# Small operations in another order: key lows, weight lows and a strided addition

## The edit

Three edits. GpSimd makes the low part of head 0's key ahead of the low part of the projection (`projL`), where it came behind it. GpSimd's weight lows 1 and 2 wait until VectorE's shift 0 and shift 1 are done. VectorE's addition on a head's six row sums reads and writes them in a strided order (columns 0, 3, 1, 4, 2, 5) where it took them one after the other.

```diff
+        def turned_pair(ap):
+            return ap.rearrange("p (a b) -> p b a", b=HALF)
...
             nc.gpsimd.tensor_copy(projH[:], proj2[:]).then_inc(s_proj, 1)
             pool.wait_ge(s_proj, 2)
-            nc.gpsimd.tensor_tensor(projL[:], proj2[:], projH[:].bitcast(F32), ALU.subtract).then_inc(s_proj, 1)
-            pool.wait_ge(s_proj, 3)
             pool.wait_ge(s_turned, 16)
             nc.gpsimd.tensor_copy(TOPH[0:D, 0], turned[0:D]).then_inc(s_first_key, 1)
             pool.wait_ge(s_first_key, 1)
             nc.gpsimd.tensor_tensor(KM[0:D, 0], turned[0:D], TOPH[0:D, 0].bitcast(F32), ALU.subtract).then_inc(s_first_key, 1)
             pool.wait_ge(s_first_key, 2)
+            nc.gpsimd.tensor_tensor(projL[:], proj2[:], projH[:].bitcast(F32), ALU.subtract).then_inc(s_proj, 1)
+            pool.wait_ge(s_proj, 3)
             pool.wait_ge(s_top, 2)
             split_v(0)
...
             row_scale(0)
+            pool.wait_ge(s_shift, 1)
             low(1)
             row_scale(1)
+            pool.wait_ge(s_shift, 2)
             low(2)
             low(3)
             low(4)
...
-                        nc.vector.tensor_scalar(einv[:, st], esum[:, st], 1e-9, None, ALU.add).then_inc(s_inv, 1)
+                        nc.vector.tensor_scalar(turned_pair(einv[:, st]), turned_pair(esum[:, st]), 1e-9, None, ALU.add).then_inc(s_inv, 1)
```

## The computation

```python
# attention: B=2, H=8, S=768, D=64, 6 hash bits
mask = q_bucket[..., :, None] == k_bucket[..., None, :]    # buckets: signs of q @ proj, k @ proj
scores = np.where(mask, scale * (q @ k.T), -1e9)
attn = softmax(scores)                                     # the row's sum + 1e-9
x = attn @ v                                               # laid out as (B, S, H*D)
# first block
mixed = real(fft(fft(x, axis=1), axis=2))
u = x + mixed
un = (u - mean(u)) / sqrt(var(u) + 1e-6)
x = u + relu(un @ w_ch1) @ w_ch2
# second block
theta = x @ w_theta
y = w_tok_r @ (x * cos(theta)) + w_tok_i @ (x * sin(theta))
u = x + y
out = u + relu(u @ w_ch)
```

## Where the time went without the edit

| what | value |
|---|---|
| time, median of 3 runs | 720.42 us (718.0 to 720.54) |
| the profiled execution: its own time, its span | 718.1 us, 716.2 us |
| PE busy | 704.2 us, 98% |
| DVE busy | 406.7 us, 57% |
| ACT busy | 342.6 us, 48% |
| POOL busy | 329.7 us, 46% |
| the chain that ended last | PE 90%, DVE 6%, POOL 2%, issue 2% |
| granted TensorE clock, mean | 1.0 of full speed |

### One profiled run, no edit

How to read it: one execution, slowest core, us unless ns; L and a number is a source line. 1 busy time by engine, 2 the same in 40 slices (tenths; PEclk the granted TensorE clock), 3 DMA queues, 4 the chain that set the end, 5 groups by cost and what they waited for, 6 DMA issues and landing times.

```text
span 716.2 us, 10759 instructions
## 1 busy us (share of the span) xinstructions
PE 704.2 (98%) x3746; PEld 603.7 (84%) x3746; DVE 406.7 (57%) x828; ACT 342.6 (48%) x694; POOL 329.7 (46%) x295
## 2 busy tenths in 40 slices
PE   7999999999999999999999999999999999999998
PEld 4999999999999888888888888888888888888876
DVE  7999998999899578333121221212425457744443
ACT  5999999999999555232111111111232433232111
POOL 6788888889979679553000000110053655211100
PEclk9999999999999999999999999999999999999999
DMA  6544464446332123220000001110012120000002
GB/s 184 125 126 112 121 164 110 113 121 169 85 87 79 45 60 104 76 89 28 0 1 1 0 1 45 33 49 0 1 49 85 45 67 15 7 24 16 16 30 88
DMA packets 39508, 45.97 MB, mean 64 GB/s; under 512 B 15546, under 2 KB 26936, under 8 KB 39456
## 3 DMA queue, kind: packets, MB, share of 16 engines
q1 hardware_dynamic: 36016, 41.16, 20.3%
q0 software_dynamic: 3296, 4.09, 2.5%
q10 hardware_dynamic: 144, 0.05, 0.0%
HBM read 29.23 MB, written 3.15 MB: 45 GB/s over the span
## 4 chain that ended last, share of the span: by engine, by line
PE 90%; DVE 6%; POOL 2%; issue 2%; ACT 0%; DMA 0%; POOLq 0%; ACTq 0%; DVEq 0%
PE PS L1030 21%; PE PS L1032 21%; PE PS L1031 21%; PE PS L1123 7%; PE PS L1167 4%; PE PS L1168 4%; PE PS L1186 4%; PE PS L1187 4%; DVE negmax L1417 2%; DVE ETL L1426 1%; PE PS L1278 1%; PE PS L1134 1%; PE PS L1203 1%; DMA const<-in_projb_dram 0%; DVE bias L1419 0%
## 5 line engine op out<-in xcount | busy, mean ns | idle before, releaser
L1575 DVE SCALAR_TENSOR_TENSOR HL<-PS,HH 128x512 fp32r<-128x512 f32 x48 | 33.1, 690 | 154.5 <-ACT HH L1016 154.5
L1016 ACT ACTIVATE HH<-PS 128x512 fp32r<-128x512 f32 x48 | 28.7, 598 | 183.0 <-PE PS L1032 183.0
L898 ACT ACTIVATE E<-PS,bias,factor 128x768 f32<-128x768 f32 x96 | 95.5, 994 | 13.1 <-DVE factor L1420 7.0
L1417 DVE TENSOR_REDUCE negmax<-PS 128x1 f32<-128x768 f32 x96 | 90.9, 947 | 12.4 <-PE PS L1168 12.2
L1426 DVE TENSOR_TENSOR ETL<-PS,ETH 128x384 fp32r<-128x384 f32 x192 | 97.1, 547 | 1.2 <-ACT ETH L891 1.2
L891 ACT ACTIVATE ETH<-PS 128x384 fp32r<-128x384 f32 x192 | 83.3, 487 | 1.5
L1123 PE MATMUL PS<-ident,E 128*128 128x128 f32 x576 | 79.2, 272 | 0.3
L1030 PE MATMUL PS<-UTH,W 128*128 128x512 f32 x192 | 75.7, 394 | 0.0
L1032 PE MATMUL PS<-UTH,W 128*128 128x512 f32 x192 | 74.8, 390 | 0.0
L1032 PE MATMUL PS<-W2H,HL 128*128 128x512 f32 x192 | 74.7, 389 | 0.0
L1031 PE MATMUL PS<-UTL,W 128*128 128x512 f32 x192 | 74.7, 389 | 0.0
(11 more groups left out here) (205 smaller groups left out, 1552.0 us busy)
## 6 DMA issues: line engine op xcount, KB each, us to landing
RAW<-in_moe_w_ch_dram SPq DMA_DIRECT2D x32, 256.0 KB, 2.7
QK<-in_qk_dram SPq DMA_DIRECT2D x16, 384.0 KB, 4.4
VR<-in_v_dram SPq DMA_DIRECT2D x16, 192.0 KB, 2.7
out_dram<-fin SPq DMA_DIRECT2D x12, 256.0 KB, 2.0
QM<-TOPH SPq DMA_DIRECT2D x15, 192.0 KB, 2.8
KM<-TOPL SPq DMA_DIRECT2D x15, 192.0 KB, 3.1
TOPL<-QM SPq DMA_DIRECT2D x15, 192.0 KB, 2.7
TOPH<-TOPH SPq DMA_DIRECT2D x15, 192.0 KB, 3.0
```

The costliest lines, as they stand in the source:

```text
L898: nc.scalar.activation(E[:, tile % NE, :], s_bank(tile)[:, 0:S], ACT.Exp, bias=bias[:, t:t + 1], scale=factor[:, t:t + 1], accum_out=esum[ ...
L1417: nc.vector.tensor_reduce(negmax[:, t:t + 1], s_bank(tile)[:, 0:S], AX_X, ALU.max, negate=True).then_inc(s_max, 1)
```

## A guess before measuring

The prediction took TensorE, busy for 98% of the span, to bound the kernel. From 720.42 us it took 1.65 us (passage), 0.05 us (start) and 0 (strided addition), giving 718.7 us, range 716.4 to 720.6 us.

## On the chip

About level: a run takes 0.33% less time than it did.

| | before | after |
|---|---|---|
| time, median of 10 runs | 719.97 us (718.0 to 720.54) | 716.26 us (715.9 to 718.99) |
| ratio after to before | | 0.9967 (95% interval 0.9954 to 0.998) |
| the profiled execution: its own time, its span | 718.1 us, 716.2 us | 718.99 us, 717.2 us |
| mean granted TensorE clock of that execution | 1.0 | 0.995 |

The kernel became faster by 0.33% by the ratio (0.2 to 0.46%), 2.4 us of 720. The execution of the changed kernel that was profiled took 718.99 us, the longest of its ten, so the spans must not be set against each other: its first 20 us ran otherwise.

A forecast was written before the change was run, and what follows sets the result against it.

The forecast's parts named there:

- Each shift falls from 1.2 to about 0.16 us because GpSimd's weight low runs beside it: Passage to the MLP: with the lows waiting, VectorE's two shifts take about 0.16 us each, 1.05 us less, twice.
- Of the 2.1 us, TensorE's own work lets 1.65 us through: Before the transposes at 265.63 us: TensorE idles 1.66 us, so no more than about 1.65 us can come back.
- The weight lows stay ahead of TensorE: Passage to the MLP: GpSimd's weight lows wait a fraction of a microsecond, yet should be ahead of TensorE.
- way to a slower kernel: First MLP products: late weight lows and update stall TensorE, 721.4 us; slower by over 0.5% had chance 0.03.
- The key's low part comes up to 1 us sooner, 0.05 us of it lasts: Start: the swap on GpSimd starts tile 0 up to about 1 us sooner; VectorE's queue leaves 0.05 us.
- The strided addition spares the rare held-up one, behind matmuls that hide it: 0: VectorE's addition on six sums: strided order spares the rare held-up one (585 against 160 ns), hidden by matmuls: 0.
- 720.42 - 1.65 - 0.05 = 718.7 us, range from 716.4 us: Whole kernel: starting time less the passage's 1.65 us and the start's 0.05 us; range 716.4 to 720.6 us.
- The size of the change, 1.7 us: Whole kernel: from 720.42 to 718.7 us, a change of 0.24%, about as large as the earlier times' scatter.

## Afterwards

### Why the prediction was right about the passage, and which of its terms missed

The main cause of the measured gain is at the passage to the MLP: two shifts of 128x2 numbers on VectorE were held for a whole weight low of GpSimd, and TensorE waited for what stands behind them. Holding two weight lows back until the shifts are done took each shift from 1.25 and 1.21 us to 0.16 us. With the two waits alone the kernel took 716.92 us against 718.51 us (0.9975, interval 0.9965 to 0.9985), which is within the interval of the whole change: 0.9967 (0.9954 to 0.998) when it was first measured, 0.9976 (0.9965 to 0.9987) when it was measured again. The key's low part put first, alone, gave 1.0004 (0.9995 to 1.0014), and the strided addition, alone, 1.0002 (0.9991 to 1.0013).

The prediction's steps one by one:

- *Each shift falls from 1.2 to about 0.16 us because GpSimd's weight low runs beside it.* Right. The shifts took 0.16 us, and with only the second one protected the first kept its 1.25 us. The page "SBUF — State Buffer" of the Trainium skill, section "Who interferes with whom", says that a VectorE instruction with two SBUF inputs contends with a GpSimd instruction that reads SBUF, and that the one issued second is blocked until the first is done. The traces agree: in the kernel with only the second shift protected, the low began at 259.78 us and the first shift at 259.83 us, and they ended at 261.06 and 261.08 us.
- *Of the 2.1 us, TensorE's own work lets 1.65 us through.* The mechanism is right, and the size a little small. From the first matmul of the second batch's cosine part to the first MLP matmul it took 9.69 us before, 7.83 us after and 8.62 us with only the second wait: 1.86 us in two steps of 1.07 and 0.79 us. The term was read as TensorE's idle time behind the end of the last matmul (263.70 us and 0.28 us). But the matmuls ahead of it start 0.12 us apart, though each takes 0.28 us, so the next could have started 0.16 us before that end. That makes 1.81 us; the last 0.05 us are the stretch from the transposes to the MLP, 6.21 us before and 6.16 us after.
- *The weight lows stay ahead of TensorE.* True for the lows themselves: in the trace no matmul at the passage or in the first 20 us of the MLP waits for one. But in the whole change they meet VectorE's update about 4 us into the MLP, and the update takes 2.92 us, where it takes 1.63 us with the waits alone. TensorE then waits 0.16 us for a hidden row's low part, a product comes 0.32 us later, and at the last matmul 0.43 us of the gain are gone. The prediction had late lows and updates at the first MLP products only as its way to a slower kernel, with the whole 1.65 us lost and 1 us added; in its sum the term stands at nothing. With the waits alone the loss is not there.
- *The key's low part comes up to 1 us sooner, 0.05 us of it lasts.* The first half missed: it came 0.20 us sooner with the full clock in the whole change, and 0.40 us sooner in the one profiled execution with this edit alone. The 1.04 us of the projection's low part was itself a hold by VectorE's two-input operation (in its new place it takes 0.28 us). With it out of the way the hold fell on the copy of the key, which went from 0.82 us to 1.40 and 1.50 us in two executions; in the third the key's transfer landed only behind that VectorE operation, and the copy took 0.82 us again. The second half was right: nothing measurable lasted (1.0004, 0.9995 to 1.0014), as VectorE's own queue sets tile 0's maximum.
- *The strided addition spares the rare held-up one, behind matmuls that hide it: 0.* The 0 is right and the reason is not: nothing is spared. With this edit alone median and maximum of the duration stay (160 and 585 ns before, 163 and 592 ns), and five of the sixteen additions are held in either order, so the hold isn't rare either. That matmuls would hide a freed addition was never put to a test, so the number came out by luck. Of this the page "VectorE: DVE Perf Modes" of the Trainium skill, section "What auto-detection actually checks", says that a one-input operation in SBUF takes the mode with two ports if the outermost dimensions that are not 1 of input and output are both even or equal. By that rule the strided pattern keeps the mode, since its outermost dimension is 3 on both sides; the unchanged holds agree.
- *720.42 - 1.65 - 0.05 = 718.7 us, range from 716.4 us.* By the ratio, 0.9967 of 720.42 us, the result is 718.0 us and in the range; the median by itself, 716.26 us, is 0.14 us below it. What failed there is the base of the sum, 720.42 us. The runs of either kernel fall in two groups some 2 us apart, and that base, a median of three runs, is one of the upper group. When the change was first measured, 7 of 10 runs of the kernel before were at 719.76 us or above, and 3 of 10 of the changed one at 718.18 us or above. Compared within a group the change is 718.17 to 716.22 us and 720.12 to 718.42 us, so 1.95 and 1.7 us. Measured again, the groups gave 1.61 and 1.80 us, and the shares were alike (4 of 17 and 3 of 12). So the 3.7 us between the first medians is most likely the change and an uneven mixture; the counts are small, and for the first ten runs of the kernel before the clock isn't on record, so their groups are told by time alone.
- *The size of the change, 1.7 us.* It agrees with the 1.6 to 1.95 us within the groups, in part by luck. From the first matmul of the cosine part to the last matmul of the kernel it is 450.38 us before, 448.55 us with the two waits alone (1.83 us less) and 448.95 and 448.94 us in two executions of the whole change (1.43 and 1.44 us less): the passage gave 0.21 us more than its term, and the 0.43 us of the loss in the MLP were not in the sum. What is left between 1.43 us and the groups' numbers is of the size by which executions at the full clock differ ahead of the cosine part (it begins at 262.15 to 262.65 us).

### What to carry to other kernels

A tiny VectorE operation with two SBUF inputs that takes as long as a GpSimd operation beside it may be held and not slow, as the shifts were (1.25 us against 0.16 us); look at whether both end together, and let the long one wait for the short one where a critical chain passes through it. Moving one held operation away can hand the hold to its successor, as with the copy of the key, so ask which operation will stand in that window next. Where the gain is about as large as the scatter, sort the runs by granted clock before taking a base, and compare a stretch between two named matmuls rather than whole spans.

### What the runs showed of the hardware that was not expected

At the start, TensorE came to one of two courses with the same program. In one, seen in four profiled executions, the clock stays at 2.4 GHz past 10 us. In the other, seen in three, the projection matmuls take 1.93 us rather than 1.05 to 1.56 us, TensorE then waits about 1.1 and 0.9 us, and the granted clock goes to 1.2 GHz between 10 and 11 us and comes back between 13 and 14 us at the earliest and between 17 and 18 us at the latest. It costs about 2 us: the cosine part begins at 264.16 to 264.58 us in the three and at 262.15 to 262.65 us in the four. One of the three is the kernel with the two waits alone, whose start is as before, so the edits at the start aren't needed for it. All kernels that were run ten times or more had both groups of times; what chooses between them was not tried.

A VectorE operation that waits for GpSimd isn't always next. With GpSimd's operations back to back it waited for the running one with the two waits alone (1.63 us), and for the running one and the whole next one in both executions of the whole change (2.92 us).
